# Layer 2's up-projection by 15 block products for 18, over two token tiles and three column blocks

**Trace summary.** How to read it: one execution, slowest core, us unless ns; L and a number is a source line. 1 busy time by engine, 2 the same in 40 slices (tenths; PEclk the granted TensorE clock), 3 DMA queues, 4 the chain that set the end, 5 groups by cost and what they waited for, 6 DMA issues and landing times.

```text
span 917.5 us, 15097 instructions
## 1 busy us (share of the span) xinstructions
PE 912.0 (99%) x6400; PEld 746.6 (81%) x6400; DVE 370.5 (40%) x607; ACT 329.6 (36%) x651; POOL 183.2 (20%) x159
## 2 busy tenths in 40 slices
PE   9999999999999999999999999999999999999998
PEld 6788888888888888888888888888888888888886
DVE  7746344525443344334222343343343343343332
ACT  6644323232333233242221343433433333333333
POOL 4976102111111111010755570000000000000000
PEclk9999999999999999999999999999999999999999
DMA  8653211121131121141311210100200100100000
GB/s 317 200 165 110 90 44 68 55 90 56 56 105 40 56 110 55 39 129 47 115 49 55 81 47 1 68 2 1 69 1 0 70 1 11 60 0 1 35 1 36
DMA packets 24425, 58.14 MB, mean 63 GB/s; under 512 B 2336, under 2 KB 8096, under 8 KB 24352
## 3 DMA queue, kind: packets, MB, share of 16 engines
q1 hardware_dynamic: 19952, 48.48, 15.8%
q10 hardware_dynamic: 4400, 8.65, 2.5%
HBM read 47.68 MB, written 9.44 MB: 62 GB/s over the span
## 4 chain that ended last, share of the span: by engine, by line
PE 98%; DVE 1%; ACT 0%; issue 0%; DVEq 0%; ACTq 0%
PE up_ps L695 32%; PE up_ps L772 21%; PE acc_ps L709 16%; PE acc_ps L786 11%; PE att_ps L786 11%; PE att_ps L587 2%; PE att_ps L650 1%; PE att_ps L655 1%; PE att_ps L619 1%; PE att_ps L636 1%; PE att_ps L644 1%; PE up_ps L729 1%; ACT A L827 0%; DVE first_rk L1017 0%; DVE first_A L1040 0%
## 5 line engine op out<-in xcount | busy, mean ns | idle before, releaser
L695 PE MATMUL up_ps<-x_cut,w_up 128*128 128x512 f32 x1296 | 307.2, 391 | 0.2 <-ACT x_cut L840 0.2
L695 PEld LDWEIGHTS up_ps<-x_cut,w_up 128*128 128x128 f32 x1296 | 241.7, 188 | 52.9 <-issue 3.0
L899 ACT ACTIVATE g_cut<-tmp 128x512 fp32r<-128x512 f32 x168 | 106.2, 632 | 214.6 <-DVE tmp L1122 141.8
L1130 DVE SCALAR_TENSOR_TENSOR g_cut<-tmp,g_cut 128x512 fp32r<-128x512 f32 x168 | 125.5, 747 | 117.5 <-ACT g_cut L899 117.5
L709 PE MATMUL acc_ps<-g_cut,w_down 128*128 128x512 f32 x648 | 157.3, 390 | 0.0
L709 PEld LDWEIGHTS acc_ps<-g_cut,w_down 128*128 128x128 f32 x648 | 121.2, 188 | 26.0 <-issue 0.6
L1124 DVE SCALAR_TENSOR_TENSOR tmp<-tmp,up_ps 128x512 f32<-128x512 f32 x96 | 66.1, 688 | 182.9 <-ACT tmp L893 182.9
L893 ACT ACTIVATE tmp<-up_ps,three 128x512 f32<-128x512 f32 x96 | 66.2, 690 | 171.0 <-PE up_ps L772 171.0
L1122 DVE TENSOR_TENSOR tmp<-tmp,up_ps 128x512 f32<-128x512 f32 x72 | 49.5, 688 | 169.5 <-PE up_ps L695 169.5
L772 PE MATMUL up_ps<-x_cut,w_up 128*128 128x512 f32 x432 | 105.7, 389 | 0.0
L772 PE MATMUL up_ps<-x_cut,w_in_first 128*128 128x512 f32 x432 | 105.4, 389 | 0.0
(11 more groups left out here) (107 smaller groups left out, 557.3 us busy)
## 6 DMA issues: line engine op xcount, KB each, us to landing
nat<-in_natural SPq DMA_DIRECT2D x20, 704.0 KB, 6.0
rkT<-in_rk_turned SPq DMA_DIRECT2D x20, 512.0 KB, 3.8
w_raw<-in_moe_w_out SPq DMA_DIRECT2D x28, 192.0 KB, 2.4
layer_out_T<-stage ACTq DMA_DIRECT2D x6, 768.0 KB, 3.4
x_cut<-layer_out_T SPq DMA_DIRECT2D x6, 768.0 KB, 4.3
outT<-stage ACTq DMA_DIRECT2D x5, 768.0 KB, 3.3
w_raw<-in_moe_w_in SPq DMA_DIRECT2D x12, 256.0 KB, 4.3
first_rk<-in_rk_turned SPq DMA_DIRECT2D x4, 512.0 KB, 5.9
```

The costliest lines, as they stand in the source:

```text
L695: mm = pe.matmul(up_ps[:, m, :], w_up[i // PB][:, a, m, c, cols], x_cut[:, t % 2, b, c, :], start=(z == 0), stop=(z == len(order) - 1))
L899: nc.scalar.activation(g_cut[:, n % GR, HI, :], tmp[:, n % 2, :], ACT.Copy, scale=1.0 if n < TILES * N1 else 1.0 / 6.0).then_inc(s_gh, 1)
L1130: dve.scalar_tensor_tensor(out=lo, in0=tmp[:, n % 2, :], scalar=1.0 if n < TILES * N1 else 1.0 / 6.0, in1=hi.bitcast(F32), op0=ALU.mult, o ...
```

**Starting point.**

| | before |
|---|---|
| median time | 919.77 us |
| profiled execution, span | 917.5 us |
| TensorE busy | 912.0 us (99%), 6400 matmuls |
| VectorE busy | 370.5 us (40%) |
| ScalarE busy | 329.6 us (36%) |
| GpSimd busy | 183.2 us (20%) |
| layer 2 up, matmuls (two groups of 432) | 864 |
| layer 2 down, matmuls | 864 |
| chain that ended last | 98% TensorE |

**Task.**

```python
# attention: batch 4, 8 heads, 768 steps, head size 48 -> x of 3072 tokens x 384
cur = einsum('bhd,bhe->bhde', u * k_t, v_t)
y_t = einsum('bhd,bhde->bhe', r_t, state + cur)
state = w * state + einsum('bhd,bhe->bhde', k_t, v_t)
# layer 1: w_a, w_b of 384 x 1536, w_out of 1536 x 384
x = ((x @ w_a) * (x @ w_b)) @ w_out
# layer 2: w_in of 384 x 2048, w_out of 2048 x 384
h = x @ w_in
g = h * clip(h + 3.0, 0.0, 6.0) / 6.0
out = g @ w_out
```

**Change tried.** Over a pair of token tiles and three column blocks, the up-projection is a product of a 2 x 3 by a 3 x 3 matrix of blocks: 18 block products. An exact bilinear identity gives the same six results from 15 products ("forms") of sums of token blocks by sums of weight blocks. Five units of three column blocks make 15 of the 16; the sixteenth is done by six plain products a pair. In detail:

- The sums of weights are built and cut by GpSimd during layer 1 (tiles 1 to 4), 32 events of which two are laid in each chunk of attention, and stored in DRAM; a unit's 15 come back in three chunks of five through a ring of four buffers, for each of the three pairs anew. The weights down are cut in the same way and stay in SBUF once loaded.
- The 15 token forms of a pair: VectorE adds, ScalarE takes the high part, GpSimd the low part. Those of the first pair are made in layer 1's last tile, those of the next ones during the late down-products of the pair before.
- A unit's products go to five banks (L, R, X, Y, Z) in a fixed order. ScalarE copies seven partial results, VectorE makes nine additions, and the six results (a to f) are clipped, multiplied and cut. Nine of the down-products of the unit before ("fills") are laid between a unit's products; the second tile's results are kept and its down-products follow when the pair's units are through.
- All down-sums use one set of three banks. The last two down blocks of layer 1 move into the first unit of layer 2.
- The clip's 1/6 is put into its activation.

The core of the diff:

```diff
+P_ORDER = (1, 3, 9, 2, 14, 5, 4, 10, 7, 6, 12, 11, 8, 15, 13)
+AT_ORDER = {form: n for n, form in enumerate(P_ORDER)}
+BANK_OF = {3: "R", 10: "X", 9: "Y", 1: "L", 11: "Y", 5: "R", 2: "L", 12: "X", 14: "Z", 4: "L", 7: "R", 6: "L",
+           8: "R", 15: "Z", 13: "L"}
+OPENS = (1, 3, 9, 10, 15)
...
+PER_PAIR = 16
+PRODUCTS_OF_PAIR = UNITS * FORMS + 6
...
+SUMS = ("d part", "b part", "a part", "f", "a", "merge", "c", "b", "d")
+COPIES = ("S1", "S3", "S2", "S9", "S4", "S6", "S8")
+OUT_ORDER = "facbed"
...
+EARLY_OUTS, LATE_OUTS = "acb", "fde"
...
+X_STEPS = (8, 4, 5, 10, 9, 11, 12, 1, 3, 2, 15, 14, 6, 13, 7)
...
+            x_first = sb("x_forms_first", [P, FORMS - HELD, 2, TOK], F32R, layer2, ALIGN)
+            ring = sb("w_in2_ring", [P, RINGS, CHUNK, 2, P], F32R, layer2, ALIGN)
+            g_cut3 = sb("g_cut3", [P, 1, 2, TOK], F32R, layer2, ALIGN)
         w_up = [sb("w_up0", [P, 2, 2, KC, PIECE], F32R, align=ALIGN)]
...
+        def keep_prepared(sp, e):
+            sp.wait_ge(s_ready, e + 1)
+            if e < PER_PAIR:
+                n = CHUNK if e < PER_PAIR - 1 else 4
+                sp.dma_start(in2_kept[e].rearrange("p (f z j) -> p f z j", f=CHUNK, z=2)[:, 0:n],
+                             in2_cut[:, 0:n].bitcast(F32)).then_inc(s_kept, 16)
+                if e == PER_PAIR - 1:
...
+            sp.wait_ge(s_x_cut, B * TILES)
+            for q in range(12):
+                load_out2(sp, q, s_dg)
+            sp.wait_ge(s_ub, N1 * TILES)
+            for n in range(RINGS):
+                load_chunk(sp, n)
...
+                    if (e := event_of(t, slot, 0)) is not None:
+                        prepare(pool, e)
...
+            elif part == 1:
+                minus(sums[0], w(1, 0), w(2, 0))
+                plus(sums[1], w(0, 2), w(2, 2))
+                pool.wait_ge(s_prep, prepared[0])
+                minus(sums[2], w(1, 1), sums[0])
+                minus(sums[3], sums[0], w(1, 2))
+                minus(sums[4], sums[1], w(0, 0))
+                minus(sums[1], sums[1], w(0, 1))
+                forms = [sums[3], sums[4], w(1, 1), sums[2], sums[1]]
...
+                if t + 1 < TILES:
+                    for i in range(N1 - LAG, N1):
+                        down1(pe, t, i)
...
+        def product2(pe, p, u, form):
+            role, at = BANK_OF[form], AT_ORDER[form]
+            n = PER_PAIR * p + 3 * u + at // CHUNK
...
+            elif form == 2:
+                pe.wait_ge(s_copy, copied(p, u, "S1"))
+            elif form in (14, 5):
+                pe.wait_ge(s_copy, copied(p, u, "S3"))
...
+            elif form == 8:
+                pe.wait_ge(s_sum, summed(p, u, "merge"))
+            elif form == 15:
+                pe.wait_ge(s_mult2, outs(p, u, "f"))
+            elif form == 13:
+                pe.wait_ge(s_copy, copied(p, u, "S8"))
+            passes(pe, unit_bank(p, u, role), ring[:, n % RINGS, at % CHUNK], x_form(form),
+                   first=form in OPENS).then_inc(s_prod2, 1)
...
+        def single2(pe, p, first, parts, out):
+            n = PER_PAIR * p + PER_PAIR - 1
+            for z, (weight, form) in enumerate(parts):
+                passes(pe, out, ring[:, n % RINGS, weight], x_form(form), first=first and z == 0).then_inc(s_prod2, 1)
...
+        def fill(pe, p, u, n):
+            b, j = divmod(n, KC)
+            if u > 0:
+                down2(pe, p, 3 * (u - 1) + b, (j,))
+            elif p > 0:
+                down2(pe, p - 1, 2 * PER_PAIR - 3 + b, (j,))
+            elif n < KC:
+                for z in (2 * n, 2 * n + 1):
+                    down1(pe, TILES - 1, N1 - LAG + z // KC, (z % KC,))
+        def unit2(pe, p, u):
+            product2(pe, p, u, 1)
+            product2(pe, p, u, 3)
+            fill(pe, p, u, 0)
+            fill(pe, p, u, 1)
+            product2(pe, p, u, 9)
+            product2(pe, p, u, 2)
+            product2(pe, p, u, 14)
+            product2(pe, p, u, 5)
+            product2(pe, p, u, 4)
+            product2(pe, p, u, 10)
+            product2(pe, p, u, 7)
+            product2(pe, p, u, 6)
+            product2(pe, p, u, 12)
+            fill(pe, p, u, 2)
+            product2(pe, p, u, 11)
+            fill(pe, p, u, 3)
+            fill(pe, p, u, 4)
+            product2(pe, p, u, 8)
+            fill(pe, p, u, 5)
+            product2(pe, p, u, 15)
+            fill(pe, p, u, 6)
+            product2(pe, p, u, 13)
+            fill(pe, p, u, 7)
+            fill(pe, p, u, 8)
...
+            for p in range(PAIRS):
+                for u in range(UNITS):
+                    unit2(pe, p, u)
+                one, two = unit_bank(p, UNITS, "R"), unit_bank(p, UNITS, "L")
+                chunk_loaded(pe, PER_PAIR * p + PER_PAIR - 1)
+                pe.wait_ge(s_mult2, outs(p, UNITS - 1, "a"))
+                single2(pe, p, True, ((0, 5),), one)
+                down2(pe, p, 3 * (UNITS - 1))
+                pe.wait_ge(s_copy, (len(COPIES) * UNITS + 1) * (p + 1))
+                single2(pe, p, False, ((1, 11), (0, 10), (2, 8)), one)
+                single2(pe, p, False, ((2, 4), (3, 14)), two)
+                for i in range(3 * (UNITS - 1) + 1, PER_PAIR):
+                    down2(pe, p, i)
...
+        def x_high2(act, p, n):
+            form = X_STEPS[n]
+            if n < HELD:
+                act.wait_ge(s_xraw, 16 * 2 * (p + 1))
+            else:
+                act.wait_ge(s_xsum, (FORMS - HELD) * p + n - HELD + 1)
+            if p > 0:
+                act.wait_ge(s_prod2, PRODUCTS_OF_PAIR * p)
...
+        def copy_s1(act, p, u):
+            act.wait_ge(s_prod2, done2(p, u, 1))
+            if u > 0:
+                act.wait_ge(s_sum, summed(p, u - 1, "a"))
+            else:
+                act.wait_ge(s_xlow, FORMS * p + X_AT[15] + 1)
+            nc.scalar.activation(spare[:, 1], unit_bank(p, u, "L"), ACT.Copy).then_inc(s_copy, 1)
...
+            dve.tensor_tensor(out=x_buffer(form), in0=one, in1=other, op=op).then_inc(s_xsum, 1)
...
+        def add_up(dve, out, in_bank, in_sbuf):
+            dve.tensor_tensor(out=out, in0=in_bank, in1=in_sbuf, op=ALU.add).then_inc(s_sum, 1)
+        def sum_parts(dve, p, u):
+            l, r, x, y, z = (unit_bank(p, u, role) for role in ROLES)
+            dve.wait_ge(s_prod2, done2(p, u, 5))
+            dve.wait_ge(s_copy, copied(p, u, "S2"))
+            add_up(dve, held("d"), r, held("d"))
```

More of the change, by code:

```diff
@@ L318, in build, with bank @@
         x2T_v = x2T.rearrange("(c p) t -> p c t", p=P)
+        in2_v = [w_in2[c * P:(c + 1) * P, 0:3 * UNITS * P].rearrange("p (l u j) -> p l u j", l=3, u=UNITS)
+                 for c in range(KC)]
+        BANKS = [att_ps[:, 0], att_ps[:, 1], up_ps[:, 1], att_ps[:, 2], up_ps[:, 0]]
+        def bank(u, role):
+            places = list(range(5))
+            for _ in range(u):
+                l, r, x, y, z = places
+                places = [y, x, z, l, r]
+            return BANKS[places[ROLES.index(role)]]
@@ L319, in build, with event_of @@
+        X_FREED_BY = {11: 10, 3: 9, 2: 11, 15: 3, 14: 2, 6: 4, 7: 8}
+        def event_of(t, slot, phase):
+            return next((2 * (B * (t - 1) + j) + n for n in range(2) for j in range(B)
+                         if t >= 1 and t + 1 < TILES and slot == OFFSET + phase + PREP[n] + PERIOD * j), None)
         outT_v = outT.rearrange("(c p) t -> p c t", p=P)
@@ new lines, in load_x_raw, with load_chunk @@
+        def load_x_raw(sp, p):
+            for t in range(2):
+                tile = 2 * p + t
+                sp.dma_start(tmp2[:, KC * t:KC * (t + 1), :], x2T_v[:, :, tile * TOK:(tile + 1) * TOK]).then_inc(s_xraw, 16)
+        def load_chunk(sp, n):
+            if n >= RINGS:
+                sp.wait_ge(s_prod2, products_through(n - RINGS))
+            c = n % PER_PAIR
+            m = CHUNK if c < PER_PAIR - 1 else 4
+            sp.dma_start(ring[:, n % RINGS, 0:m].bitcast(F32),
+                         in2_kept[c].rearrange("p (f z j) -> p f z j", f=CHUNK, z=2)[:, 0:m]).then_inc(s_ring[n % RINGS], 16)
@@ L547, in pool_general @@
                 cut_low(pool, m)
-            pool.wait_ge(s_y, CHUNKS)
+            for e in range(2 * PER_PAIR):
+                prepare(pool, e)
             pool_layer2(pool)
-        def pool_layer2(pool):
[L552 to L560, removed]
+        prepared = [0]
@@ new lines, in step, with minus, plus, cut_both @@
+        def step(ins):
+            prepared[0] += 1
+            ins.then_inc(s_prep, 1)
+        def minus(dst, one, other):
+            step(nc.gpsimd.tensor_tensor(out=dst, in0=one, in1=other, op=ALU.subtract))
+        def plus(dst, one, other):
+            step(nc.gpsimd.tensor_tensor(out=dst, in0=one, in1=other, op=ALU.add))
+        def cut_both(pool, sources, cuts, kept):
+            pool.wait_ge(s_prep, prepared[0])
+            if kept is not None:
+                pool.wait_ge(*kept)
+            for src, dst in zip(sources, cuts):
```

(72 more changed lines are left out.)

579 lines of the change are left out of this document (445 added, 134 removed).

**Outcome.** Run time went up by 1.4%.

| | before | after |
|---|---|---|
| median time | 919.82 us | 932.71 us |
| profiled execution, span | 917.5 us | 931.5 us |
| TensorE busy | 912.0 us (99%) | 897.2 us (96%) |
| VectorE busy | 370.5 us (40%) | 450.5 us (48%) |
| ScalarE busy | 329.6 us (36%) | 394.8 us (42%) |

The ratio of the times is 1.0145, with a 95% interval from 1.0131 to 1.0160: slower, where 896 us was forecast. The 135 matmuls are gone, and at 0.226 us they are worth 30.5 us; the span grew by 14.0 us, so 44.5 us came in elsewhere.

What follows compares the result with a forecast made beforehand. The prediction took TensorE to bound the kernel: 919.8 us less 30.5 us for removed matmuls plus 9 us of added waits gave about 898 us. It leaned to 896 us, range 888 to 908.

Steps and rivals of the forecast that it cites:

- What the change removes: Layer 2's up-projection: 45 matmuls fewer per pair, 135 over three pairs, 30.5 us off TensorE's chain of waits.
- No waiting inside a unit: Layer 2's units: each copy or sum is ready at least 1.4 us before its user; 2 us over 15 units.
- The first load of weight sums: After the last up-product of layer 1: the ring's first 0.66 MB chunk is fetched only then, costing 3 us.
- The turns from pair to pair at 1 us each: Layer 2, between pairs: two turns, with 15 forms to build and cut behind two buffers, cost 1 us each.
- GpSimd in the attention stage at 2 us: Attention stage: 7 us per event, 17 us a chunk, nearly fills GpSimd; 2 us for late keys.
- The way to the other side: Attention stage: GpSimd at 0.8 us per small operation falls behind, TensorE waits 35 us for keys, 930 us; slower 0.05.

**Why the prediction was wrong.**

The main cause of the slower kernel, 932.7 us for 919.8, is the turn from one pair of tiles to the next, where VectorE and GpSimd exclude each other. VectorE builds the next pair's sums of tokens and cuts low parts there with both operands in SBUF, GpSimd cuts the low parts of those sums from SBUF at the same time; VectorE's sums then take 1.1 to 1.3 us on average instead of 0.69, and TensorE waits 18.0 us in two turns and runs at a lower clock behind them for another 8.4 us. With the 15 low parts of each turn moved to VectorE, work added to the engine that was late, the kernel took 905.3 us instead of 932.7, and the two turns 68.4 us instead of 91.9. With subtractions on GpSimd added to that version, which nobody waits for, it took 933.0 us; with memsets there instead, 905.7 us.

The Trainium skill says the same on the page "SBUF — State Buffer", in the section "Who interferes with whom": a VectorE instruction with two SBUF inputs contends with a GpSimd instruction that reads SBUF, not with one that only writes it. By the same page's "Summary: rules for kernel authors" the second one to issue is blocked until the first has finished. The traces agree, with 1.10 us per instruction on both engines when both read, and 0.69 us on VectorE beside memsets.

Point by point:

- **What the change removes: right.** 135 matmuls at 0.226 us, 30.5 us. With the low parts given to VectorE, GpSimd's work on the weights spread evenly and three orders changed (one where layer 1 passes into layer 2, two for the last waits) the kernel took 893.4 us, 26 us under the kernel before.
- **No waiting inside a unit: right.** 2 us were allowed for the 15 units of three column blocks; behind the first one TensorE does 68 matmuls in 15 us without a wait.
- **The first load of weight sums: right, and a little high.** They come back into buffers that overlie layer 1's weights, so TensorE has to wait at the seam between the layers. 3 us were forecast (5.9 us less 2 us of cover would be 3.9), 1.9 us measured. The seam's two other waits, 1.2 us for the copy of layer 1's sums and 0.8 us for a gated result, were not in the sum.
- **The turns from pair to pair at 1 us each: the step that failed.** They cost 26.4 us, waits and clock together. The forecast's sum took VectorE's 0.69 us from a row of the kernel before and set GpSimd's 1.3 us beside it, as if both ran at once. Added up one after the other, 15 low parts of 1.3 us, 12 sums and some 11 low parts of the down operands at 0.69 us are 35 us by estimate, against 13 down blocks of 2.04 us, 26.5 us; in the trace the first turn's work on VectorE runs from 631.4 to 663.0 us, 31.6 us. The kernel before had hints: its low part, with two SBUF operands, took 747 ns on average, though 692 ns from 610 to 780 us, where GpSimd was idle, and its product, with one in PSUM, 688 ns; GpSimd's same subtraction took 1449 ns in one place and 1290 in another.
- **GpSimd in the attention stage at 2 us: right mechanism, wrong size.** The price of a small operation was near, 0.46 to 0.63 us on average for 0.5 guessed, but an event (one batch of sums and cuts of weights) of 16 operations took 7.7 to 8.7 us for 7. The forecast saw GpSimd nearly filled, 17 us a chunk of 17, and priced that as 2 us. Two such events and the chunk's own three products took 19.7 us where a chunk before took about 17.5, so GpSimd fell behind by some 2 us a chunk. Layer 1 ended 12.5 us later. With the events spread evenly, at nearly the same load in the same windows, the two waits in layer 1 were gone, and the kernel took 921.8 us; with the stores alone moved in SyncE's queue the waits stayed, 931.6 us.
- **The clock: left out.** Behind waits of 2 to 4 us nine matmuls took up to 4.21 us instead of 2.20. That is 4.8 us in layer 1 and 8.4 us in the turns, 13 us of the 44.5 (what came in beside the 30.5 us saved: 14.0 us of span more). The fall is not certain: after the same wait of 3.03 us in layer 1, nine matmuls took 2.99 us in the changed kernel and 2.34 us, at a clock of 1.00, in a version in which GpSimd writes zeros in place of the turns' low parts and layer 1 is the same. With 64 matmuls for nobody laid into the turns the kernel took 929.4 us, but the turns were as long as without them (92.1 us for 91.9), and the gain was layer 1's clock.
- **The way to the other side** was named as GpSimd falling behind in the attention stage by 35 us, 930 us. The time came out at 932.7 us, near that number by luck: by that way came only 12.5 us, and the price of 0.8 us that it asked for was not met.

How GpSimd's delay gets to TensorE in layer 1 can be read in the changed kernel's timeline:

```profile
190.08 1.01 POOL L658 TENSOR_TENSOR nat<-nat 128x384 f32<-128x384 f32 x1
191.18 1.02 POOL L661 TENSOR_TENSOR nat<-nat,u_all 128x384 f32<-128x384 f32 x1
...
192.23 0.55 DVE L1533 TENSOR_REDUCE own<-nat 128x8 f32<-128x384 f32 x1 [5.97 <-POOL nat L661]
...
195.77 0.69 DVE L1700 SCALAR_TENSOR_TENSOR g_cut<-tmp,g_cut 128x512 fp32r<-128x512 f32 x1 [0.69 <-ACT g_cut L1258]
...
196.52 1.71 PE L971 MATMUL acc_ps<-g_cut,w_down 128*128 128x512 f32 x6 [3.03 <-DVE g_cut L1700]
```

The view ends at 198 us, so it counts six of the last line's nine matmuls. POOL is GpSimd, DVE VectorE; the brackets give the wait before an instruction and what ended it. L658 and L661 are GpSimd's own products of the chunk, to which it comes only when two events are through; VectorE stands for 5.97 us before a reduction that needs them, and behind it in its queue stands the low part that TensorE's next down block wants. The wait is put down to VectorE, and the cause is two steps further back.

**What to carry to other kernels.**

Before adding work to an engine "that is idle", ask what its neighbour does in that stretch: two-operand SBUF instructions on VectorE and reading instructions on GpSimd add up as on one engine, so price their sum against the stretch, and where the sum is too long let VectorE do it alone, since it is the faster (0.69 us for 1.29 us here). Read the load by chunk rather than by stage: GpSimd at some 63 us of 80 made TensorE wait with two events in a chunk and not with the same events spread. Reckon with the clock behind waits of 2 us or more on TensorE, without counting on it: here it made 25 us of waits in layer 1 and the turns into 38, but one version ran at 1.00 behind two waits of 3 us. And before a gain of a few us is put down to an edit, compare in both traces the stretch that was edited: of the 3.3 us that came with the 64 matmuls, none lay there.

**What had not been expected of the hardware.**

- The two engines take turns, instruction by instruction, as far as the means tell: a VectorE instruction of 0.60 us from start to start, beside GpSimd subtractions of 240 columns, gives 1.10 us per instruction on both engines, so GpSimd's share of each is about 0.5 us, by difference.
- It costs nothing where there is slack: 150 subtractions beside layer 2 of the kernel before raised its low parts from 0.69 to 1.35 us from 610 to 780 us and left the time at 919.5 us.
- The clock is not the same in every execution of the same work. The kernel with the low parts on VectorE took 903.1 us at a mean clock of 1.000 and 908.6 us at 0.994. Layer 1's two waits, 6 to 7 us in all, cost 4.8 us of clock in the changed kernel and none in the version in which only the turns' low parts were left blank.
